# Scores and transposes as 64-row tiles in bank pairs, values in a score bank that is free

**Profiler page.** The page is one execution under the profiler, slowest core; times in us unless marked ns, Lnnn a source line. Parts: engine busy times, 40 slices in busy tenths (PEclk is TensorE's granted clock), DMA queues, the critical chain, the costliest instruction groups (busy, mean ns, idle before and its releaser), DMA issues.

```text
span 820.7 us, 17555 instructions
## 1 busy us (share of the span) xinstructions
PE 814.5 (99%) x6922; PEld 773.2 (94%) x6922; DVE 438.5 (53%) x994; ACT 396.2 (48%) x1020; POOL 401.7 (49%) x294
## 2 busy tenths in 40 slices
PE   8999999999999999999999999999999999999998
PEld 7899888989889899999999999999999999998987
DVE  7999999999999864423232322413224123366231
ACT  7999999999999843212111211212212112334232
POOL 5999877888775100190470831905509248057000
PEclk9999999999999999999999999999999999999999
DMA  6454444334432022000000000000000103122221
GB/s 168 114 131 117 116 100 116 99 87 110 105 87 69 15 74 82 26 1 31 1 30 1 1 30 1 1 30 2 30 1 1 56 14 94 59 84 96 82 81 65
DMA packets 28768, 49.37 MB, mean 60 GB/s; under 512 B 5456, under 2 KB 15248, under 8 KB 28688
## 3 DMA queue, kind: packets, MB, share of 16 engines
q1 hardware_dynamic: 25648, 43.18, 19.8%
q10 hardware_dynamic: 3040, 5.08, 1.7%
HBM read 38.81 MB, written 8.85 MB: 58 GB/s over the span
## 4 chain that ended last, share of the span: by engine, by line
PE 96%; POOL 2%; DVE 1%; DMA 0%; issue 0%; SPq 0%; ACT 0%; POOLq 0%; ACTq 0%
PE psum L181 11%; PE psum L833 8%; PE psum L832 8%; PE psum L834 8%; PE psum L819 8%; PE psum L817 8%; PE psum L818 8%; PE psum L338 7%; PE psum L349 7%; PE psum L339 5%; PE psum L1121 2%; PE psum L1122 2%; PE psum L1123 2%; PE psum L1138 2%; PE psum L1139 2%; PE psum L1140 2%
## 5 line engine op out<-in xcount | busy, mean ns | idle before, releaser
L965 DVE SCALAR_TENSOR_TENSOR h_lo<-psum,h_hi 128x288 fp32r<-128x288 f32 x128 | 58.6, 458 | 243.0 <-ACT h_hi L886 243.0
L886 ACT ACTIVATE h_hi<-psum 128x288 fp32r<-128x288 f32 x128 | 52.7, 412 | 254.5 <-PE psum L819 253.8
L819 PE MATMUL psum<-u_split,w_lo 128*128 128x288 f32 x508 | 150.4, 296 | 0.0
L817 PE MATMUL psum<-u_split,w_hi 128*128 128x288 f32 x508 | 150.2, 296 | 0.0
L818 PE MATMUL psum<-u_split,w_hi 128*128 128x288 f32 x508 | 150.0, 295 | 0.0
L1039 POOL TENSOR_TENSOR conv<-x_t,cw 128x576 f32<-128x576 f32 x14 | 16.1, 1153 | 241.0 <-DVE x_t L973 240.4
L584 DVE TENSOR_REDUCE neg_max<-psum 128x1 f32<-128x576 f32 (+1 forms) x160 | 119.2, 745 | 20.2 <-PE psum L339 20.2
L593 DVE SCALAR_TENSOR_TENSOR probs<-psum,thresh,exp_scores 128x576 f32<-128x576 f32 (+1 forms) x160 | 129.3, 808 | 0.0
L435 ACT ACTIVATE exp_scores<-psum,neg_max 128x576 f32<-128x576 f32 (+1 forms) x160 | 118.3, 739 | 0.0
L338 PE MATMUL psum<-qk_split 128*128 128x288 f32 (+1 forms) x320 | 103.7, 339 | 1.2 <-DVE probs L593 0.4
L817 PEld LDWEIGHTS psum<-u_split,w_hi 128*128 128x128 f32 x508 | 95.6, 188 | 0.7
(11 more groups left out here) (135 smaller groups left out, 1917.7 us busy)
## 6 DMA issues: line engine op xcount, KB each, us to landing
qk_raw<-in_qk SPq DMA_DIRECT2D x60, 288.0 KB, 4.3
out<-o_sb ACTq DMA_DIRECT2D x17, 256.0 KB, 2.0
v_main<-in_v SPq DMA_DIRECT2D x16, 256.0 KB, 4.5
w_stage<-in_w SPq DMA_DIRECT2D x16, 256.0 KB, 2.8
conv<-in_w SPq DMA_DIRECT2D x16, 256.0 KB, 2.6
conv_dram<-conv SPq DMA_DIRECT2D x7, 576.0 KB, 2.8
gates<-conv_dram SPq DMA_DIRECT2D x7, 576.0 KB, 3.7
w_val_stage<-in_w_val SPq DMA_DIRECT2D x4, 256.0 KB, 3.1
```

The source lines that it names most:

```text
L817: nc.tensor.matmul(out, w1_hi[:, cols], u_hi[:, half, d], start=(d == 0), stop=False)
L819: mm = nc.tensor.matmul(out, w1_lo[:, cols], u_hi[:, half, d], start=False, stop=(d == DB - 1))
```

**Timings so far.**

- time, median of 3 runs (lowest, highest): 822.62 us (822.57, 822.89)
- span of the profiled execution: 820.7 us
- granted TensorE clock, mean: 1.000
- TensorE matmuls busy, of the span: 814.5 us, 99%
- VectorE, ScalarE, GpSimd busy, of the span: 438.5 us (53%), 396.2 us (48%), 401.7 us (49%)
- TensorE's share of the chain that ended last: 96%
- row maximum (L584), mean of one: 745 ns, x160
- masked weights (L593), mean of one: 808 ns, x160
- exponential (L435), mean of one: 739 ns, x160
- copy of transposed weights (L462), mean of one: 497 ns, x160
- high part of a part of w_ch1 (L467), one at 158.60 us: 620 ns
- 17.80 us of attention (145.00 to 162.80 us), busy: TensorE 17.80, VectorE 16.34, ScalarE 16.70, GpSimd 14.18 us

**Computes.**

```python
batch, n_heads, seq, head_dim = (4, 8, 576, 64)
def _attn_ref(q, k, v, tau):
    scale = 1.0 / np.sqrt(q.shape[-1])
    scores = scale * np.matmul(q, k.transpose(0, 1, 3, 2))
    thresh = np.max(scores, axis=-1, keepdims=True) - tau
    scores = np.where(scores >= thresh, scores, -1000000000.0)
    scores = scores - np.max(scores, axis=-1, keepdims=True)
    attn = np.exp(scores)
    attn = attn / (np.sum(attn, axis=-1, keepdims=True) + 1e-09)
    return np.matmul(attn, v).astype(np.float32)
# x = heads side by side, [4, 576, 512]; then
# _moe_ref: u = x + (x^T U V)^T ; y = u + relu(u w_ch1) w_ch2
# _moe2_ref: (sigmoid(causal conv of y) * (y w_val)) w_out
```

**Change tried.** Blocks of queries all have 128 rows; the last starts at row 448 and repeats 64 rows of the fourth, and only its new 64 rows are transposed and weighed. The two copies of the queries in partitions 0 to 63 and 64 to 127 are now both high parts, with the low parts in a tensor of their own, and the lower and the upper 64 partitions hold the left and the right 288 keys. A score unit is three products (high by high, low by high, high by low) of two matmuls of 64 rows each, one for either bank. The transposes are 64 rows each, the two row halves of a block into banks 6 and 7. The values are accumulated in a score bank that is free at that time. ScalarE copies the transposed weights in two instructions per step where it took three. The threshold is computed on VectorE, for two units at once. The loops of the three engines get a new order. The last steps keep transposes of up to 128 rows.

```diff
-Q_START = [0, 128, 256, 384, 480]
-Q_ROWS = [128, 128, 128, 96, 96]
-QB = len(Q_ROWS)
+Q_START = [0, 128, 256, 384, 448]
+QB = len(Q_START)
 STEPS = PAIRS * QB
+LAST_TURNS = STEPS - 3
...
+def new_queries(m):
+
+    return slice(TAIL if m % QB == QB - 1 else 0, P)
...
-    k_lo = sb("k_lo", [P, 6, S], F32R)
+    q_lo = sb("q_lo", [P, 6, S], F32R)
...
+    def keys_high(hd):
+        return split[:, hd % 6, 1, 0:HALF]
+
+    def keys_low(hd):
+        return split[:, hd % 6, 1, HALF:S]
+
+    def col_of(n):
+        return (n + 1) % 6
+
+    def scores(n):
+        return psum[:, 2 * (n % 3):2 * (n % 3) + 2, 0:HALF]
+
+    def value_bank(m):
+
+        return 2 * ((2 * m + 1) % 3) if m < LAST_TURNS else O_BANK
...
     def weigh_values(pe, m):
-        rows, pair = Q_ROWS[m % QB], m // QB
+        new, pair = new_queries(m), m // QB
         if m % QB == 0:
             pe.wait_ge(v_in[pair % 3], 48 * (pair // 3 + 1))
         pe.wait_ge(t_evac, 2 * m + 2)
-        pe.wait_ge(tail_evac, m + 1)
+        if m < LAST_TURNS:
+            pe.wait_ge(probs_done, 2 * m + 5)
+        else:
+            pe.wait_ge(tail_evac, m - LAST_TURNS + 1)
         for kb in range(KM + 1):
             v_block = v_main[:, pair % 3, kb] if kb < KM else v_tail[:, pair % 3]
             for a in range(2):
-                moving = pt[:, m % 3, a * KM + kb, 0:rows] if kb < KM else pt[:, m % 3, 2 * KM, 0:rows]
-                mm = nc.tensor.matmul(psum[D * a:D * a + D, O_BANK, 0:rows],
-                                      v_block[:, D * a:D * a + D], moving,
+                moving = pt[:, m % 3, a * KM + kb if kb < KM else 2 * KM, new]
+                mm = nc.tensor.matmul(psum[D * a:D * a + D, value_bank(m), new], v_block[:, D * a:D * a + D], moving,
                                       start=(kb == 0), stop=(kb == KM))
...
+            if a:
+                until(pe, o_evac, n // 2 - 2)
+
+        def score_part(n, product, h):
+
+            b, hd = n // 2 % QB, 2 * (n // UNITS) + n % 2
+            rows, part = slice(Q_START[b], Q_START[b] + P), slice(D * h, D * h + D)
+            queries = q_lo[part, hd % 6, rows] if product == 1 else split[part, hd % 6, 0, rows]
+            keys = keys_low(hd)[part] if product == 2 else keys_high(hd)[part]
+            return nc.tensor.matmul(psum[:, 2 * (n % 3) + h, 0:HALF], queries, keys,
+                                    start=(product == 0), stop=(product == 2))
+
+        def score_rows(n):
+            await_queries(n)
+            for product in range(3):
+                for h in range(2):
+                    mm = score_part(n, product, h)
             mm.then_inc(s_ready, 1)
 
+        def turn_halves(m, block, keys):
+
+            for h in range(new_queries(m).start // D, 2):
+                part = slice(D * h, D * h + D)
+                mm = nc.tensor.transpose(psum[:, T_BANK + h, block * D:block * D + D], keys[part], ident[part, part])
+            return mm
+
+        def turn_first(m):
+
+            pe.wait_ge(probs_done, 2 * m + 1)
+            until(pe, t_evac, 2 * m)
+            for kb in range(KM):
+                mm = turn_halves(m, kb, probs[:, (m + 1) % 3, kb * P:kb * P + P])
+            mm.then_inc(t_ready, 1)
+
+        def turn_second(m):
+
+            pe.wait_ge(probs_done, 2 * m + 2)
+            pe.wait_ge(t_evac, 2 * m + 1)
+            for kb in range(KM):
+                start = S + TAIL + kb * P
+                turn_halves(m, kb, probs[:, (m + 1) % 3, start:start + P])
+            turn_halves(m, KM, probs[:, (m + 1) % 3, KM * P:KM * P + P])
+            pe.wait_ge(inv_spread, m + 1)
+            turn_halves(m, KM + 1, inv_cols[:, m % 3]).then_inc(t_ready, 1)
+
         def transpose_main(m, a):
-            n, rows = 2 * m + a, Q_ROWS[m % QB]
-            pe.wait_ge(probs_done, n + 1)
-
-            until(pe, t_evac, n)
+            new = new_queries(m)
+            pe.wait_ge(probs_done, 2 * m + a + 1)
+
+            pe.wait_ge(t_evac, 2 * m + a)
             for kb in range(KM - a):
                 at = a * (S + TAIL) + kb * P
-                mm = nc.tensor.transpose(psum[:, T_BANK, kb * P:kb * P + rows],
-                                         probs[0:rows, (m + 1) % 3, at:at + P], ident[0:rows, 0:rows])
+                out = psum[:, T_BANK, kb * P:kb * P + P]
+                mm = nc.tensor.transpose(out[:, new], probs[new, (m + 1) % 3, at:at + P], ident[new, new])
             mm.then_inc(t_ready, 1)
 
...
-        for i in range(STEPS):
-            if i < 2:
-                run_warm(4)
+        for i in range(2):
+            run_warm(4)
             score_rows(2 * i + 1)
-            if i < 2:
-                run_warm(4)
-            if i == STEPS - 1:
-                transpose_tokens(0)
-                transpose_tokens(1)
-            if i > 1:
-                transpose_main(i - 2, 1)
-                transpose_tails(pe, i - 2)
-            if i + 1 < STEPS:
-                score_rows(2 * i + 2)
-            else:
-                transpose_tokens(2)
-                transpose_tokens(3)
-            if i > 0:
-                transpose_main(i - 1, 0)
-            if i > 1:
-                weigh_values(pe, i - 2)
-
+            run_warm(4)
+            score_rows(2 * i + 2)
+        turn_first(0)
+        for i in range(2, STEPS - 1):
+            score_rows(2 * i + 1)
+            turn_second(i - 2)
+            score_rows(2 * i + 2)
+            turn_first(i - 1)
+            weigh_values(pe, i - 2)
+
+        score_rows(2 * STEPS - 1)
+        transpose_tokens(0)
+        transpose_tokens(1)
+        transpose_main(STEPS - 3, 1)
+        transpose_tails(pe, STEPS - 3)
+        transpose_tokens(2)
+        transpose_tokens(3)
+        transpose_main(STEPS - 2, 0)
+        weigh_values(pe, STEPS - 3)
...
+        def evac_halves(m, a, blocks, turned):
+
+            act.wait_ge(t_ready, 2 * m + a + 1)
+            first = new_queries(m).start // D
+            out = pt[:, m % 3, blocks].rearrange("p k (c q) -> p k c q", c=2)[:, :, first:2]
+            banks = psum[:, T_BANK + first:T_BANK + 2, 0:turned * D].rearrange("p c (k q) -> p k c q", q=D)
+            nc.scalar.copy(out, banks).then_inc(t_evac, 1)
+
+        def evac_first(m):
+            evac_halves(m, 0, slice(0, KM), KM)
+
+        def evac_second(m):
+            evac_halves(m, 1, slice(KM, 2 * KM + 2), KM + 2)
...
+        exponent(0)
+        first_queries_high(2)
         for i in range(STEPS - 1):
+            if i > 0:
+                guard_sums(i - 1)
             if i > 1:
-                spread_inverse(i - 2)
-            threshold(2 * i)
-            exponent(2 * i)
-            if i == 0:
-                first_queries_high(2)
+                evac_second(i - 2)
+            exponent(2 * i + 1)
+            if i > 0:
+                evac_first(i - 1)
+                spread_inverse(i - 1)
             if i % QB == QB - 1:
                 w1_high(i // QB)
-            if i > 1:
-                evac_main(i - 2, 1)
-                evac_tails(act, i - 2)
-            if i > 0:
-                guard_sums(i - 1)
-            threshold(2 * i + 1)
-            exponent(2 * i + 1)
-            if i > 0:
-                evac_main(i - 1, 0)
-
-        spread_inverse(STEPS - 3)
-        threshold(2 * STEPS - 2)
-        exponent(2 * STEPS - 2)
+            exponent(2 * i + 2)
...
+        def threshold(first, last):
+
+            cols = slice(col_of(first), col_of(last) + 1)
+            dve.wait_ge(max_done, last + 1)
+            nc.vector.tensor_scalar(thresh[:, cols], neg_max[:, cols], -1.0, neg_offset[:], ALU.mult, ALU.add
+                                    ).then_inc(thr_done, 1)
...
         maximum(0)
+        threshold(0, 0)
         first_queries_low(1)
-        for i in range(STEPS):
-            if i > 0:
-                weights(2 * i - 1)
-            if i > 2:
-                normalise(dve, i - 3)
+        weights(0)
+        for i in range(STEPS - 1):
             maximum(2 * i + 1)
-            weights(2 * i)
             if i > 0:
                 reciprocal_sums(i - 1)
-            if i + 1 < STEPS:
-                maximum(2 * i + 2)
+            maximum(2 * i + 2)
+            threshold(2 * i + 1, 2 * i + 2)
+            weights(2 * i + 1)
+            if i > 1:
+                normalise(dve, i - 2)
+            weights(2 * i + 2)
+        maximum(2 * STEPS - 1)
+        threshold(2 * STEPS - 1, 2 * STEPS - 1)
+        reciprocal_sums(STEPS - 2)
...
-        "qk": np.stack([queries, keys], axis=2),
+        "qk": np.stack([np.concatenate([queries, keys[:, :, h * HALF:(h + 1) * HALF]], axis=2) for h in range(2)], axis=1),
```

More of the change, by code:

```diff
@@ L95, in attention @@
     q_scale = sb("q_scale", [P, 1])
-    neg_max = sb("neg_max", [P, 5])
-    thresh = sb("thresh", [P, 5])
+    neg_max = sb("neg_max", [P, 6])
+    thresh = sb("thresh", [P, 6])
     row_sum = sb("row_sum", [P, 2 * QB])
@@ L158, in transpose_tails @@
     def transpose_tails(pe, m):
```

(40 more changed lines are left out.)

67 lines of the change are left out of this document (33 added, 34 removed).

**Effect.** Run time went up by 10.8%.

The changed kernel takes 911.15 us (median of 4 runs, 910.67 to 912.27) where the kernel before takes 822.70 us: a ratio of 1.1077, 95% interval 1.1061 to 1.1092, 88 us slower. 842 us had been forecast.

What follows compares the result with a forecast made beforehand. A closed ScalarE and VectorE loop was to bind the attention: 3.59 us a step, 18.2 us for five against 17.09, +18 us over 16 pairs, plus 2 to 3 us of TensorE waits: 842 us, range 828 to 862.

Steps and rivals of the forecast that it cites:

- the loop that was to bring most of it: Attention step, ScalarE and VectorE: a closed loop of 3.59 us a step, whatever TensorE does; about +18 us in all.
- TensorE's waits: Attention: the second copy needs transposes behind scores that wait for the normalised values; 2 to 3 us added.
- the sum: Attention, five steps: loop terms plus corrections, 18.2 us against 17.09, +1.1 us for each of 16 pairs, +18 us.
- the estimate of VectorE's own work: Attention: VectorE's instructions take about 3.3 us a step, 3.1 by the table, and the threshold.
- the loop through ScalarE and VectorE: Attention step: maximum, exponential, copy, spread, next exponential, weights and handovers in a closed loop, 3.59 us.
- the one in which ScalarE also rounds a part of w_ch1: Attention: the high part of w_ch1 sits in the loop once per pair, about +0.5 us.
- That takes work from TensorE: Attention: dropping one of four score products and 64-row tiles side by side relieve TensorE; if not side by side, nearer 860 us.
- The other side, 814 us if copies overlapped better: Attention: copies overlap the exponential better, VectorE's own 3.3 us a step sets the pace, 814 us; faster had chance 0.10.
- the forecast ring of 3.63: Attention: the forecast ScalarE and VectorE loop, predicted at 3.59 us a step, 3.63 by a follow-up run's rows.

**Why the forecast of slower was right and its size was wrong.**

The kernel got 88 us slower, 911.15 us against 822.70. The forecast was 842 us, 828 to 862, slower with 0.86. The direction was right, that the new orders bring more than the work that is dropped; but the loop that was to bring most of it did not set the time of the changed kernel.

- **Main cause, and the step that failed: TensorE's waits were put at 2 to 3 us; the largest of them cost 21 to 32 us.** The forecast named the path (the second head's transposes stand behind scores that wait for the normalised values) but did not sum it, and it is a closed loop. The change puts the values into a score bank that is free, so the next score unit in that bank waits for the normalise that empties it. The second head's transposes stand behind that score unit in TensorE's order, their copy behind them, the first head's transposes wait for the copied banks, the values stand behind those, and normalise waits for the values: 4.20 us a step, where a step took 3.42 us on average (17.09 for five). With only the second head's transposes moved ahead of that score unit, the ordinary step fell to 3.71 us and the kernel took 876.7 us, 34.4 less, the clock's part included; with the stalls of the threshold (below) out of the way first, the same move brought it from 881.4 to 860.0 us, 21.4 less. With the values in a bank of their own, the ordinary step fell from 4.20 to 3.62 us and the kernel from 881.4 to 849.6 us, 31.8 less; but that run leaves out half of the transposes, and what their absence alone gives was not measured.
- **Not priced: the threshold on VectorE.** It had no place in the sum, only in the estimate of VectorE's own work (3.3 us a step where 3.1 were read). In an ordinary step it takes 0.23 us, but it can run to the end of the GpSimd instruction beside it: 1.45 us beside a GpSimd instruction of 1.63 us, once for each pair of heads on the path, 5.26 us for such a step against 4.20. 16 times 1.06 us is 17 us. The Trainium skill, "SBUF — State Buffer", Who interferes with whom, states that a tensor_scalar on VectorE can take the port pair that it shares with GpSimd and that whichever of the two comes second is then held for the other's whole instruction. The trace agrees: the threshold ended at 148.41 us, the GpSimd instruction at 148.39. Two instructions of one column, 0.209 us each, never waited, and with them in its place the kernel took 881.4 us.
- **Not priced: TensorE's clock.** The granted clock was 1.00 in the whole kernel before and 0.91 in 60 to 340 us after, with stretches at 0.50, the level of 1.2 GHz, behind some of the steps in which a stalled threshold had left TensorE idle for 1.57 us. Steps there took 5.5 to 5.9 us. With eight transposes a step that nobody reads, in TensorE's idle time, the clock was 1.00 in that stretch and the kernel took 896.6 us, 14.6 us less.
- **Right in size, shown only in part: the loop through ScalarE and VectorE.** It was forecast at 3.59 us a step (exponential, copy, spread, exponential, weights, maximum) and 18.2 us for five. In the changed kernel it did not set the time: with both exponentials put ahead of the copy, which breaks it, the ordinary step stayed at 4.20 us. In the run with the values in a bank of their own, steps were 3.62 us and five took 18.6. Of these the one in which ScalarE also rounds a part of w_ch1, 4.14 us where about 4.1 were forecast, is the loop's: with the exponentials ahead of the copy there too, it fell to 3.62 us. The other steps did not get shorter by that. They are held by VectorE's own list, 3.62 us with single-column thresholds, which the forecast had put at 3.3 us. That both come out alike is luck.
- **The sum.** 88 us are 32 (from 881.4 to 849.6 us: the loop through the score bank, and half of the transposes), 17 (stalled thresholds), about 13 (the rest of the 29.7 us that single-column thresholds gave back, put down to the clock) and 26 (what stays with 849.6 us). Of the last, about 7 us come with the blocks: in the old kernel they alone gave 830.1 us.
- **"That takes work from TensorE": true, and not where it was thought to pay.** 64-row score tiles do run side by side, a pair in 0.13 us. But with them alone in the old kernel it took 834.6 us, 12 us more: weight loads stand still for 0.17 to 0.19 us whenever tiles of 64 rows and tiles of 128 rows meet. In the changed kernel the transposes are 64-row tiles as well, so such a change comes only around the values, as before; that it has no part in the loss is argued from this order and not measured.
- **The other side, 814 us if copies overlapped better,** did not come about: VectorE's own list, taken as 3.3 us a step, measured 3.62 (about 3.5 with the two-column threshold, 0.32 us start to start in place of 0.43), and no run with any part of the change came below 830 us.

What stays open: whether any order of the changed kernel would beat the old one. With the threshold on VectorE it should not: about 3.5 us of VectorE's own instructions a step are, by estimate, 17.5 us for five, more than the 17.09 before. Three more orders gave 873.5 to 877.4 us and ran into a loop of copy, transposes and scores; one of them had the threshold on ScalarE. The values in the free columns of bank 6 were not tried, because TensorE would write there while ScalarE reads the bank; the Trainium skill, "PSUM — Partial Sum Buffer", PSUM bank collisions raise a hardware error, states that two of these engines at one bank at a time raise an error, at whatever columns; no run here shows it.

**What to carry to other kernels.**

When a buffer is lent to a second use, write down the whole ring that the new wait closes: everything that stands in the same engine's order behind the waiter is in it, and here that made 4.20 us out of a wait for a 0.29 us instruction. Sum each ring that the new orders make, not only the first that comes out longer than the old step, since the longest one sets the time and the others can't be seen until it is gone. Sum each engine's own list beside them, start to start: here a list of 3.62 us looked like the forecast ring of 3.63, and only breaking the ring told them apart. Judge an edit by the ordinary step and not by the total alone, for a stall or a fall of the clock once in five steps moved the total by 15 to 30 us here.

**What the runs showed of the hardware that was not expected.**

- A tensor_scalar of 128x2 float32, SBUF to SBUF, waits on VectorE for a running GpSimd tensor_tensor (0.23 us alone, up to 1.45 us beside it); one of 128x1 doesn't (0.201 to 0.216 us, 160 of them). The masked weights showed no such waits (0.806 to 0.821 us each in 60 to 340 us).
- At a switch between tiles of 128 rows and of 64 rows weight loads stand still for 0.17 to 0.19 us. A score unit has two such switches; with them it took 0.77 us of TensorE where it took 0.64, although it drops one product of four, worth 0.13 us.
- With idle time of about 1 us in a step of 4.20 the granted clock stayed 1.00 (136.8 to 145.2 us). Behind a wait of 1.57 us it fell to 0.50 in some steps and not in others, and the mean over 280 us was 0.91; with four transposes in each of two gaps a step it was 1.00.
